# Issuing the next pair's first shift row ahead of the q and k loads in an attention and expert kernel

## What was changed

In `attention_loads`, the call of `lay_shift` for the next pair's head 0 is placed in front of `load_qk` for the pair behind it; before, it stood last.

```diff
                 if not first:
                     spread_inverse(p - 1)
                 spread_parts(p + 1, 1 - u, 1)
+                lay_shift(p + 1, 1 - u, 0)
                 if after_hp is not None:
                     load_qk(pair_heads(after_hp, u))
-                lay_shift(p + 1, 1 - u, 0)
```

## The program it belongs to

```python
# q, k, v: (2, 8, 768, 64); proj: (64, 6)
q_bits = (np.einsum('bhsd,dk->bhsk', q, proj) > 0)
k_bits = (np.einsum('bhsd,dk->bhsk', k, proj) > 0)
mask = q_bucket[:, :, :, None] == k_bucket[:, :, None, :]   # buckets made of the bits
scores = np.where(mask, scale * q @ k.T, -1000000000.0)
attn = softmax(scores)             # with the maximum of each row taken off first
x = attn @ v                       # then reshaped to 1536 tokens x 512
h = x @ w_in
x = (h * sigmoid(h)) @ w_out
# then a top-1 mixture of 8 experts over the tokens with x @ w_skip > 0
...
```

## The kernel as it stood

| what | value |
|---|---|
| time, median of 3 runs | 654.28 us (654.07 to 655.12) |
| the profiled execution: its time, its span | 656.53 us, 654.6 us |
| granted TensorE clock, mean | 0.989 of full speed |
| TensorE (PE) busy | 632.9 us, 97% of the span |
| VectorE (DVE), ScalarE (ACT), GpSimd (POOL) busy | 409.5, 392.2, 368.2 us |
| attention, first to last score product | 24.5 to 263 us |
| TensorE's waits for a shift row | 3.6 us in all, 3 times, longest 1.8 us |
| TensorE's waits for a q load | 1.0 us, once, at the start of the kernel |
| TensorE's score product behind ScalarE's exponentials | 0.3 us, once, longest 0.3 us |

### One profiled run, no edit

How to read it: one execution, slowest core, us unless ns; L and a number is a source line. 1 busy time by engine, 2 the same in 40 slices (tenths; PEclk the granted TensorE clock), 3 DMA queues, 4 the chain that set the end, 5 groups by cost and what they waited for, 6 DMA issues and landing times.

```text
span 654.6 us, 10946 instructions
## 1 busy us (share of the span) xinstructions
PE 632.9 (97%) x3367; PEld 559.4 (85%) x3367; DVE 409.5 (63%) x749; ACT 392.2 (60%) x602; POOL 368.2 (56%) x259
## 2 busy tenths in 40 slices
PE   8798999999999999999999999999999989999996
PEld 7688999999999989788888888888888879889885
DVE  6566777776868677443334777336767347687772
ACT  3365777777777789544445665446656343767771
POOL 2456898988989892365554445554446633322231
PEclk9899999999999999999999999999999998999999
DMA  6747687977869663054445444465444665999710
GB/s 163 153 98 171 142 198 160 196 159 172 189 141 233 125 171 107 18 169 115 129 117 176 126 160 134 166 186 165 127 132 147 208 240 169 402 397 396 245 69 26
DMA packets 97984, 111.21 MB, mean 170 GB/s; under 512 B 36867, under 2 KB 63715, under 8 KB 97952
## 3 DMA queue, kind: packets, MB, share of 16 engines
q1 hardware_dynamic: 95390, 105.94, 57.5%
q10 hardware_dynamic: 962, 1.78, 1.3%
q0 software_dynamic: 1600, 3.10, 1.2%
HBM read 76.57 MB, written 13.45 MB: 138 GB/s over the span
## 4 chain that ended last, share of the span: by engine, by line
PE 56%; issue 20%; POOL 12%; DMA 4%; DVE 4%; ACT 2%; SPq 1%; POOLq 1%; ACTq 0%; DVEq 0%
PE value_ps L703 12%; POOL wo_lo L1635 7%; PE bank L913 7%; PE work_ps L664 5%; PE bank L773 5%; PE score_ps L682 5%; POOL wi_lo L1631 4%; PE score_ps L685 4%; PE bank L951 4%; PE bank L924 3%; DMA q_lm<-shift_rows 2%; DVE half_max L1272 1%; PE work_ps L649 1%; PE bank L784 1%; PE bank L783 1%
## 5 line engine op out<-in xcount | busy, mean ns | idle before, releaser
L1602 POOL TENSOR_TENSOR probs_lo<-probs,probs_hi 128x772 fp32r<-128x772 f32 x84 | 159.4, 1900 | 42.6 <-ACT probs L1028 42.6
L1272 DVE TENSOR_REDUCE half_max<-work_ps 128x1 f32<-128x384 f32 x184 | 98.6, 553 | 25.8 <-PE work_ps L664 19.5
L1635 POOL TENSOR_TENSOR wo_lo<-raw_rows,wo_hi 128x512 fp32r<-128x512 f32 x48 | 62.1, 1294 | 90.9 <-ACT wo_hi L1096 90.9
L1026 ACT ACTIVATE probs_hi<-score_ps 128x768 fp32r<-128x768 f32 x96 | 78.4, 817 | 56.1 <-PE score_ps L685 55.6
L1366 DVE TENSOR_TENSOR gf<-bank,sig 128x512 f32<-128x512 f32 x48 | 33.2, 691 | 100.6 <-ACT sig L1108 100.5
L1631 POOL TENSOR_TENSOR wi_lo<-raw_rows,wi_hi 128x512 fp32r<-128x512 f32 x48 | 70.6, 1470 | 42.4 <-ACT wi_hi L1049 40.2
L1108 ACT ACTIVATE sig<-bank 128x512 f32<-128x512 f32 x48 | 28.7, 598 | 105.5 <-PE bank L773 105.5
L1028 ACT ACTIVATE probs<-score_ps 128x768 f32<-128x768 f32 x96 | 77.8, 811 | 0.0
L782 PE MATMUL bank<-wo_hi,g_hi 128*128 128x512 f32 x188 | 73.1, 389 | 0.0
L783 PE MATMUL bank<-wo_lo,g_hi 128*128 128x512 f32 x188 | 73.1, 389 | 0.0
L784 PE MATMUL bank<-wo_hi,g_lo 128*128 128x512 f32 x188 | 73.1, 389 | 0.0
(11 more groups left out here) (197 smaller groups left out, 1332.7 us busy)
## 6 DMA issues: line engine op xcount, KB each, us to landing
w_raw<-in_moe_w SPq DMA_DIRECT2D x8, 2048.0 KB, 11.9
raw_rows<-in_moe_w_in SPq DMA_DIRECT2D x48, 256.0 KB, 2.8
raw_rows<-in_moe_w_out SPq DMA_DIRECT2D x48, 256.0 KB, 2.6
w_raw<-in_moe_w SPq DMA_DIRECT2D x16, 512.0 KB, 3.6
w_more<-in_moe_w SPq DMA_DIRECT2D x4, 2048.0 KB, 11.6
q_hh<-hi_rows SPq DMA_DIRECT2D x30, 192.0 KB, 3.5
expert_rows<-pad_rows SPq DMA_DIRECT2D x19, 257.0 KB, 4.5
raw_q<-in_q SPq DMA_DIRECT2D x16, 192.0 KB, 4.0
```

The costliest lines, as they stand in the source:

```text
L1026: act.activation(probs_hi[s % RING][:, :, 0:HALF], score_ps[s % 2][:, :, 0:HALF], ACT.Exp, scale=float(D) ** -0.5)
L1272: dve.tensor_reduce(half_max[a][:, x, h:h + 1], ps, AX.X, ALU.max).then_inc(work_free, 1)
L1602: pool.tensor_tensor(probs_lo[s % RING][:], probs[s % 2][:], probs_hi[s % RING][:].bitcast(F32), ALU.subtract).then_inc(probs_ready, 1)
L1635: pool.tensor_tensor(wo_lo[:, s, :], raw_out[:, s, :], wo_hi[:, s, :].bitcast(F32), ALU.subtract).then_inc(wo_ready, 1)
```

## Expected

TensorE, working 97% of the span, was taken to set attention's pace. Of the 1.51 us wait, some 0.4 us was given back, leaving 1.1 us (up to 2.0 us); forecast 652.9 us, 8 times in 10 between 652.0 and 654.2 us.

## Timing with the edit

About level: a run takes 0.4% less time than it did.

The kernel with the change took 652.17 us (median of 12 runs, 650.22 to 654.40) against 655.17 us (12 runs, 653.52 to 657.65) for the kernel before, timed beside it. The ratio is 0.996, with a 95% interval of 0.9944 to 0.9977: about 2.6 us faster (1.5 to 3.7 us). The profiled execution took 652.28 us.

What follows compares the result with a forecast made beforehand.

Steps and rivals of the forecast that it cites:

- The wait ahead of the second pair goes: TensorE's 1.51 us wait for the shift row at the second pair's first score product should vanish, the row issued 3.5 us earlier.
- The wait for the very first row stays: TensorE's 1.83 us wait for the very first shift row, issued before any pair, is not touched by the change.
- The later loads give back 0.4 us: At the second pair, q and k loads issued 0.78 us later delay the transposes, giving back some 0.4 us; 1.1 us remains.
- Later pairs have slack: Pairs behind the second have slack on both sides and add nothing; the 0.24 us wait at 91.16 us is probably eaten.
- Nothing behind attention absorbs it: Nothing behind the attention stage should absorb the gain of 1.1 us, up to 2.0 us, since TensorE stays full there.

Runs made afterwards that it cites:

- second comparison: The kernel before and the change, both run again unchanged beside each other on another chip: ratio 1.0014 for the kernel before against its equal, 0.9974 for the change.

## Review

### Why the prediction was right, and where its sum was too small

The forecast was 652.9 us with a gain of about 1.1 us; 652.17 us was measured, 2.6 us (1.5 to 3.7 us) below the kernel before by the ratio, and 1.7 us (0.7 to 2.7 us) in a second comparison. The wait that was to go did go, but the time was met partly by luck. The forecast lies 1.4 us below the 654.28 us that were known of the kernel before, where its own sum gives 1.1 us, and beside the change the kernel before took 655.17 us. The measured ratio of 0.996 on 654.28 us would have been 651.7 us, below the range of 652.0 to 654.2 us. Two terms were wrong, and both made the gain too small.

**The main cause.** At six boundaries between pairs, TensorE's first score product waited for a 3 KB shift row whose DMA was issued behind four loads of q and k. With the row issued first, the step from the last value product to that score product is 0.17 to 0.18 us at all six; before, it was 1.84, 0.58, 0.65, 0.38, 0.47 and 0.33 us in one trace and 1.02, 0.82, 0.78, 0.39, 0.44 and 0.18 us in another. That is 2.6 to 3.2 us of stalls, and 0.1 us behind each, where the second score product starts late as well. With the row ahead in the first pair alone the first stall went and four of the later five stayed, and in the later pairs alone the later five went and the first stayed at 1.84 us. With the loads left in place and the row set further back, behind stores as well, the steps became 3.6 to 4.3 us and the kernel 4.8% slower. The row was late mainly because it was issued late: with two of the four loads still in front of it, and the issue 1.4 us earlier, every step was 0.17 to 0.18 us.

**The wait ahead of the second pair goes: right.** It was sized at 1.51 us from the idle time on record; the stretch from the kernel's first score product up to that one became 1.65 us shorter. A second trace of the kernel before had a smaller stall there, 1.02 us of step instead of 1.84 us, so this term differs from one execution to the next.

**The wait for the very first row stays: right.** It was 1.83 us in the trace before and 1.09 us in the one after, and 0.32 to 1.83 us over all traces at an unchanged place.

**The later loads give back 0.4 us: wrong.** It was reckoned that the loads are issued 0.78 us later and land after the transposes want them. None of the transposes behind the moved loads waited in the change's trace: at the second pair they started 0.19 us after the value product ahead of them. The issue of two q loads took 1.29 us with the row in front and 2.08 us without it, so the loads were all issued by 56.66 us instead of 56.53 us (0.5 us later, counted from the kernel's first score product), and from issue to landing the k loads took 3.7 us instead of 4.3 us. With the row ahead in the later pairs alone, and with the row between the q and the k loads, one set of transposes started 0.2 us late, at one of six boundaries; that is how near the edge it is.

**Later pairs have slack: wrong, and the largest miss.** The sum took nothing for them, since the one wait of 0.24 us was to be eaten by the later loads. That was read from the list of waits, which had 0.24 us there for the row and 0.3 us put down to ScalarE. With the row ahead in the later pairs alone, the stretch from the second pair's first score product to the end of attention lost 1.60 us, and with the whole change 1.99 us. Two things hid this. The profile draws a 386-column product 0.34 us long while the next can start after 0.18 us, so idle time is understated by some 0.16 us and shorter stalls vanish. And the 0.3 us put down to ScalarE's exponentials was the row's: in the run with the first pair alone changed, the same boundary stalled by 0.49 us with the row as the releaser, and with the row ahead it was gone, though ScalarE's work was the same. The page "Perfetto Trace Analysis" of the Trainium skill warns at its head that matmul busy time is a bad measure of how close a kernel is to its limit, because matmuls are pipelined; the trace agrees, with TensorE at 97% busy before and after while 3.2 us of stalls went.

**Nothing behind attention absorbs it: right.** From the last value product of attention to the end the kernel takes 383.53 us before and 383.34 us after.

**What stays open.** The times of the kernels that move the row in some pairs only, or half as far, showed less than their traces: 1.0001 (0.998 to 1.0023) with the first pair alone, where 1.67 us went from the stretch up to the second pair's first score product, and 0.9978 (0.9957 to 0.9998) with the row between the loads. An unchanged kernel came out at 1.0014 (0.9999 to 1.0029) against itself, and the first pair's stretch varies with the granted clock, which was 1.00 from 24 to 34 us in one trace of the kernel before, 0.66 in most and 0.50 in another. In the second comparison the mean granted clock was 0.991 or more in 20 of 35 runs of the kernel before and in 1 of 12 of the change, and at a mean of 0.986, where both have runs, the change is 2.8 us faster by the medians. So part of the gain in the traces seems to be lost in the times to a lower clock, but why the clock is lower with the row moved is not shown. The first pair alone shows hardly any gain at a like clock; with the smaller first stall of the second trace its gain would be some 0.9 us, which its interval allows. The two comparisons bound the gain to 0.7 to 3.7 us, and how it splits between the first pair and the later ones rests on the traces.

### What to carry to other kernels

A tiny transfer that the bottleneck engine needs next should be issued ahead of bulk transfers that are only needed later, as soon as its data exists. To see whether a handover stalls a pipelined engine, compare the distance of the starts with that of undisturbed neighbours: the idle column misses stalls shorter than the overlap and names a releaser by inference. When the bulk moves behind the small one, look at its slack to the consumer, which here was nearly all used but held.

### What the runs showed of the hardware

A 3 KB row was not quick: at the six boundaries of the kernel before 3.1 to 4.4 us passed from its issue to the score product that waited for it, and 4.1 to 5.4 us when one or three stores of 257 KB stood in front as well. The very first row, issued ahead of its four loads in SyncE's queue, took 3.4 to 4.2 us over all traces, so the four loads cost the row by their 3.5 us of issue in front of it, and no run shows that their bytes made it slower. The section "Queues, rings and completion order" of the Trainium skill's page "DMA: Bandwidth & Descriptors" says that each DMA engine consumes the descriptors of a ring in order; the trace does not contradict this, as the row reached the score product 1.5 us later on average with the stores in front, but it does not show the order by itself.

A step of 1.84 us cost TensorE its own excess and 0.1 us; steps of 3.6 to 4.3 us cost more than their own growth. Behind one of 3.70 us of idle time the granted clock was 0.50, the lower of the two levels (1.2 of 2.4 GHz), for more than 5 us, and six such stalls made the kernel 32.8 us slower where the steps themselves grew by 19.6 us. The Trainium skill's page "TensorE: Matmul & The Clock Gate" says in Part 1 that the default state is throttled and activity releases the throttle; the trace agrees, with 1.00 granted ahead of the stall, 0.50 behind it and 1.00 again from 106 us.
